# ScalarE's order in the attention stage, the source of the low part, the last head's banks, and the first masks

### What is the reference?

```python
# attention with decay: batch 2, heads 8, sequence 768, head_dim 64
for b in range(nb):                     # blocks; kv_state carries over
    intra = (qb @ kb^T * Dmask) @ vb
    inter = (qb * lam_pow) @ kv_state
    out[:, :, sl] = intra + inter
    kv_state = lam_block * kv_state + (kb * rev_pow)^T @ vb
x = out as (batch, seq, 512)
# token mixing, then a channel MLP
u = x + (relu(x^T @ w_tok1) @ w_tok2)^T;   x = u + relu(u @ w_ch1) @ w_ch2
# Fourier mixing, layer norm, a second channel MLP
u = x + real(fft(fft(x, axis=1), axis=2)); x = u + relu(norm(u) @ w_ch1') @ w_ch2'
```

### What was edited?

ScalarE does `decay_row` of head h+2 first, then the copies of head h, and `decay_k` of head h+2 after them (head 0 excepted); the copies to `t1h` and `t2h` move from heads 2 and 3 to heads 4 and 5. `xl` is computed from `u` instead of from the bank, so TensorE waits for the copies (`u_placed`) and not for `xl`. The last head's output goes to banks 2 and 3 and waits for the masks to have read them. Three of the seven steps of head 1's mask move ahead of the states of head 0, and `decay_q(1)` behind the states of head 1.

```diff
+        def out_bank(h, b):
+            return (6 if h < H - 1 else 2) + b
...
             for h in range(H):
                 if h + 2 < H:
+                    decay_row(h + 2)
+                if h == 0:
                     decay_k(h + 2)
-                    decay_row(h + 2)
                 cols = slice(h * D, (h + 1) * D)
                 for b in range(B):
                     act.wait_ge(att_done, 2 * h + b + 1)
-                    o = bank[6 + b][:, 0:NC * D].rearrange("p (c e) -> p c e", c=NC)
+                    o = bank[out_bank(h, b)][:, 0:NC * D].rearrange("p (c e) -> p c e", c=NC)
                     copy(xh[:, NC * b:NC * (b + 1), cols], o)
                     copy(u[:, NC * b:NC * (b + 1), cols], o).then_inc(u_placed, 1)
-                if h == 2:
+                if 0 < h < H - 2:
+                    decay_k(h + 2)
+                if h == 4:
                     act.wait_ge(s_tokw, 32)
                     copy(t1h[:, :, :], t1raw[:, :, :])
-                if h == 3:
+                if h == 5:
                     copy(t2h[:, :, :], t2raw[:, :, :]).then_inc(tokh, 1)
...
                     dve.wait_ge(u_placed, 2 * h + b + 1)
-                    o = bank[6 + b][:, 0:NC * D].rearrange("p (c e) -> p c e", c=NC)
                     tiles = slice(NC * b, NC * (b + 1))
-                    minus(xl[:, tiles, cols], o, f(xh[:, tiles, cols])).then_inc(xl_ready, 1)
+                    minus(xl[:, tiles, cols], u[:, tiles, cols], f(xh[:, tiles, cols])).then_inc(xl_ready, 1)
...
             mask(0)
+            decay_mask(1, 0, 3)
             dve.wait_ge(pow_ready, 2)
             dve.wait_ge(warm_done, 1)
             states(0)
             decay_q(0)
-            decay_q(1)
-            decay_mask(1, 0, 7)
+            decay_mask(1, 3, 7)
             for h in range(1, H):
                 mask(h)
                 states(h)
+                if h == 1:
+                    decay_q(1)
                 x_lo(h - 1)
...
                 pe.wait_ge(qdec_ready, h + 1)
-                if h:
-                    pe.wait_ge(xl_ready, 2 * h)
+                if h == H - 1:
+                    pe.wait_ge(mask_done, 2 * H)
+                elif h:
+                    pe.wait_ge(u_placed, 2 * h)
...                                                     # both products of head h:
-                        mm(bank[6 + b][:, slot(c) * D:(slot(c) + 1) * D], ...
+                        mm(bank[out_bank(h, b)][:, slot(c) * D:(slot(c) + 1) * D], ...
```

More of the change, by code:

```diff
@@ L813, in _ @@
                         rows = slice(D * b, D * (b + 1))
-                        mm(bank[6 + b][:, slot(c) * D:(slot(c) + 1) * D], qdec[rows, h % 2, c, :],
+                        mm(bank[out_bank(h, b)][:, slot(c) * D:(slot(c) + 1) * D], qdec[rows, h % 2, c, :],
                            state[rows, h % 2, c - 1, :], start=(c == 1), stop=True, skip_group_check=True)
@@ L819, in _ @@
                             pe.wait_ge(mask_done, 2 * h + c // NA + 1)
-                        last = mm(bank[6 + b][:, slot(c) * D:(slot(c) + 1) * D], pt[:, h % 2, b, c, :],
+                        last = mm(bank[out_bank(h, b)][:, slot(c) * D:(slot(c) + 1) * D], pt[:, h % 2, b, c, :],
                                   vns[:, h % NI, c, D * b:D * (b + 1)], start=False, stop=True, skip_group_check=True)
```

### What does the profiler show before the change?

How to read it: one execution, slowest core, us unless ns; L and a number is a source line. 1 busy time by engine, 2 the same in 40 slices (tenths; PEclk the granted TensorE clock), 3 DMA queues, 4 the chain that set the end, 5 groups by cost and what they waited for, 6 DMA issues and landing times.

```text
span 624.9 us, 8498 instructions
## 1 busy us (share of the span) xinstructions
PE 611.8 (98%) x3516; PEld 556.6 (89%) x3516; DVE 284.4 (46%) x499; ACT 187.4 (30%) x333; POOL 66.9 (11%) x120
## 2 busy tenths in 40 slices
PE   8888899999999999999999999999999999999997
PEld 6888888899999999999998999999989999999996
DVE  6866444634333367234565842446532522222223
ACT  4565311233342233222222332222322222222220
POOL 7886000030000001000000200000000000000000
PEclk9888779999999999999999999999999999999999
DMA  8645022022133122111112112120221221112302
GB/s 315 239 163 203 1 101 68 1 88 85 35 106 102 67 69 68 35 44 58 68 35 67 44 59 68 35 68 34 68 68 67 68 68 61 42 66 67 135 1 102
DMA packets 24566, 49.04 MB, mean 78 GB/s; under 512 B 3020, under 2 KB 3920, under 8 KB 24528
## 3 DMA queue, kind: packets, MB, share of 16 engines
q1 hardware_dynamic: 23808, 46.69, 22.4%
q0 software_dynamic: 576, 1.72, 0.9%
q10 hardware_dynamic: 144, 0.10, 0.0%
HBM read 45.35 MB, written 3.15 MB: 78 GB/s over the span
## 4 chain that ended last, share of the span: by engine, by line
PE 91%; DVE 3%; DMA 3%; ACT 2%; SPq 1%; issue 0%; DVEq 0%; ACTq 0%
PE banks L762 28%; PE banks L761 28%; PE banks L760 28%; PE banks L820 4%; DMA vns<-vn_dram 3%; PE banks L826 2%; PE banks L814 1%; DVE u L612 1%; ACT lrow L303 1%; DVE qdec L509 0%; PE banks L783 0%; DVE dpad L476 0%; ACT kdec L303 0%; DVE xl L456 0%; ACT xh L303 0%
## 5 line engine op out<-in xcount | busy, mean ns | idle before, releaser
L762 PE MATMUL banks<-uth,wh 128*128 128x384 f32 x448 | 150.3, 336 | 0.0
L760 PE MATMUL banks<-uth,wl 128*128 128x384 f32 x448 | 150.3, 336 | 0.0
L761 PE MATMUL banks<-utl,wh 128*128 128x384 f32 x448 | 150.0, 335 | 0.0
L762 PE MATMUL banks<-wh,hh 128*128 128x512 f32 x336 | 132.0, 393 | 0.0
L761 PE MATMUL banks<-wl,hh 128*128 128x512 f32 x336 | 131.9, 393 | 0.0
L760 PE MATMUL banks<-wh,hl 128*128 128x512 f32 x336 | 131.6, 392 | 0.0
L456 DVE TENSOR_TENSOR wl<-raw,wh 128x1024 fp32r<-128x1024 f32 x56 | 68.4, 1224 | 128.5 <-ACT wh L303 128.2
L571 DVE SCALAR_TENSOR_TENSOR hl<-banks,hh 128x384 fp32r<-128x384 f32 x112 | 61.9, 556 | 92.1 <-ACT hh L423 92.1
L303 ACT ACTIVATE wh<-raw 128x1024 fp32r<-128x1024 f32 x56 | 59.2, 1059 | 139.2 <-PE banks L762 139.1
L423 ACT ACTIVATE hh<-banks 128x384 fp32r<-128x384 f32 x112 | 54.8, 491 | 141.2 <-PE banks L762 141.2
L760 PEld LDWEIGHTS banks<-uth,wl 128*128 128x128 f32 x448 | 84.1, 188 | 2.1
(11 more groups left out here) (154 smaller groups left out, 557.6 us busy)
## 6 DMA issues: line engine op xcount, KB each, us to landing
raw<-w1b_dram SPq DMA_DIRECT2D x32, 256.0 KB, 2.7
raw<-w2b_dram SPq DMA_DIRECT2D x32, 256.0 KB, 2.9
raw<-w1a_dram SPq DMA_DIRECT2D x24, 256.0 KB, 2.7
raw<-w2a_dram SPq DMA_DIRECT2D x24, 256.0 KB, 3.0
kTs<-kT_dram SPq DMA_DIRECT2D x8, 384.0 KB, 3.2
qTs<-qT_dram SPq DMA_DIRECT2D x8, 384.0 KB, 3.9
kns<-kn_dram SPq DMA_DIRECT2D x8, 384.0 KB, 4.7
vns<-vn_dram SPq DMA_DIRECT2D x8, 384.0 KB, 5.6
```

Source lines behind the costliest of these rows:

```text
L760: mm(o, ll, rh_, start=start, stop=False)
L761: mm(o, lh, rl_, start=False, stop=False)
L762: return mm(o, lh, rh_, start=False, stop=stop)
```

### What were the times without the change?

| what | value |
|---|---|
| device time, median of 3 | 626.91 us |
| the profiled execution's own time | 626.68 us |
| its span | 624.9 us |
| PE busy | 611.8 us (98% of the span) |
| DVE, ACT, POOL busy | 284.4, 187.4, 66.9 us |
| PE's idle time ahead of the inter-chunk products (L814), put down to `xl` | 6.4 us, in 4 of the 8 heads |
| one copy of a head's output of one batch to `xh`, to `u` | 484 ns, 487 ns mean |
| one `xl` subtraction, mean | 557 ns |
| GpSimd's masks of heads 2 to 7 | one about every 7.5 us, the last at 54.3 us |

### What did the forecast say?

TensorE bounds attention: head 0 ends at 18.7 us, six 7.0 us passes and one of 4.2 us save 17.6 us; token mixing's clock saves 2.2 us (607 us). With 2 us kept back: 609 us, range 604 to 617 us.

### Faster or slower?

The kernel now needs 2.5% less time.

| | before | after |
|---|---|---|
| device time, median of 4 runs each | 626.90 us | 610.97 us |
| the profiled execution: own time, span | 626.68, 624.9 us | 611.04, 609.2 us |
| granted clock, mean of the span | 0.973 | 0.992 |
| token mixing's first matmul starts at | 82.34 us | 68.86 us |

The ratio is 0.9753 (95% interval 0.9716 to 0.979): 15.9 us faster, inside the range that was given, near its middle.

The account below looks back on a forecast made before the run.

Parts of the forecast that it names:

- the range that was given: Device time of the changed kernel: between 604 and 617 us, around a predicted 609 us.
- TensorE waits for `xl`, because ScalarE does the keys and the row ahead of due copies: Attention's inter-chunk products: waits of 1.92 us in head 3, 6.4 us over four heads, gone after the change.
- A new wait of about 0.35 us ahead of the state products, and passes of 7.0 us: Steady attention pass: keys ready 1.9 us after the previous head, scores fill 1.61 us; pass totals 7.0 us.
- Half clock is a consequence of the waits, and goes with them: Intra-chunk products after waits: 5.38 us in head 7 against 2.89 us; full clock saves token mixing's start 2.2 us.
- The last head waits for nothing, since its banks are free: Last attention pass, head 7: no wait ahead of its products, so the pass takes 4.2 us.
- The three-deep ring of loads should just hold that pace; 2 us kept back for one stretch at half clock: Attention loads just keep up with 7.0 us passes; 2 us reserved for one clock fall, as small waits remain.
- The strongest way to the other side: Attention: clock falls in every head, passes of 12 us, ending near 632 us; slower was given a chance of 0.03.
- GpSimd's masks, one in 7.5 us, keep a lead: Attention masks on GpSimd: one in 7.5 us, with a lead, should just hold the 7.0 us pace.

### Why was the prediction right?

The main cause of the 15.9 us is ScalarE's order. Made alone in the kernel before, it brought 626.7 us to 613.5 us, 13.2 us; all the rest of the change without it brought 4.4 us (622.3 us). In the kernel before, ScalarE took a head's keys (0.94 us, waiting for a load) and its row of powers (2.34 us) ahead of copies that were already due, and TensorE waited for the low part behind those copies: 1.92 us in head 3 and 2.10 us in head 5. Behind each of these waits the clock fell to half.

Most of the gain is clock. From head 1 to token mixing, the products in the kernel before took 13.7 us longer at half clock than at full clock and those of the changed kernel 4.6 us, and token mixing's start gave back another 2.2 us: 11.3 us. The waits themselves went from 7.4 us (the four of 6.4 us and 1.0 us ahead of scores) to 3.1 us: 4.3 us. Together that is 15.6 us, beside 15.7 us between the spans. One share of it is not shown to be the change's doing: the fall in head 1, 3.1 us of product time. With the new order alone the two waits ahead of it still stood (1.09 and 0.75 us), and the clock did not fall.

The steps of the prediction, one by one:

- *TensorE waits for `xl`, because ScalarE does the keys and the row ahead of due copies; these waits go away.* They went: 6.4 us in four heads before, none between the heads after. The reason given holds for two of the four. With the new order alone those of heads 3 and 5 were gone, while 0.75 us in head 1 and 1.65 us in head 7 stayed: in head 1 VectorE came to the subtraction only after its masks and states (21.83 us), and ahead of head 7 ScalarE has no keys and no row to do. These two went with the rest of the change.
- *A new wait of about 0.35 us ahead of the state products, and passes of 7.0 us.* Right in kind, slightly high: 0.24 us, and 6.67 us from scores to scores in the two passes with that wait alone and no half clock.
- *Half clock is a consequence of the waits, and goes with them.* Right but for the one stretch told below, and the larger part of the gain. With the waits of the kernel before filled by idle matmuls, none removed, the clock stayed full in three of four runs and the time was 619.0 us, 7.7 us less. The other 8 us of distance to the changed kernel are waiting time that idle matmuls fill and do not shorten; some of them even ran past their waits.
- *The last head waits for nothing, since its banks are free.* Right: its products followed at once and took 2.89 us in place of 5.38 us. Putting the last head back into the old banks gave 614.3 us, but the wait seen there was GpSimd's, so the worth of the banks stays open.
- *The three-deep ring of loads should just hold that pace; 2 us kept back for one stretch at half clock.* This is the term that was mis-sized. The load of head 3 took 8.3 us from its first issue to its landing, where the same load before took 7.0 us; TensorE waited 1.44 us for the keys behind it, and the clock was at half from 30.0 us to about 40 us. That cost 1.2 us more wait than the 0.24 us of the other passes, and about 4.6 us in products at half clock (5.38 for 2.89, 2.93 for 1.61, 1.33 for 0.80 us and 0.3 us in the next): near 6 us, not 2. A load of head 6 that was late as well made another wait of 0.85 us, behind which the clock stood. The faster passes gave some of it back (6.35 us for head 1's, 6.67 us for two others, in place of 7.0 us), and so 609 us was forecast and 611.0 us measured: the errors partly cancelled, which is luck. With idle matmuls in the 1.44 us wait, two runs of four kept the clock full to the end and took 608.4 us.
- *Why that load came too late.* The other parts of the change brought it about: without head 1's two waits TensorE was through with head 3's scores at 26.51 us, and with the new order alone only at 28.69 us, well after that load had landed (25.2 us, 6.5 us after its first issue). The faster pace may also lengthen the load itself. In the four traced kernels that issued head 4's load from 25.0 to 25.6 us, head 3's was still under way and took 7.8 to 8.3 us; in the four that issued it at 27.2 us or later, 6.5 to 7.0 us. The loads of the other heads do not part so cleanly, so the cause of the longer load stays open.
- *The strongest way to the other side: the clock falls in every head, as every head now waits.* It did not. In every traced pass of these kernels in which a wait of 0.24 us was the only one, the clock was not seen to fall behind it. The price of this rival does not come out of its own terms either: head 0's end at 18.7 us, six passes of 12 us and a last one of 4.2 us end the stage at 94.9 us, 12.3 us later than before, which is 639 us and not near 632 us.
- *GpSimd's masks, one in 7.5 us, keep a lead.* They kept it here, with the half-clock stretch slowing the rest: head 7's mask was ready at 57.3 us and used at 60.2 us. In two profiled executions without that stretch VectorE had to wait for the mask, 0.82 us with the 1.44 us wait filled and 1.83 us with the last head back in the old banks.

The page TensorE: Matmul & The Clock Gate of the Trainium skill, section HAM oscillation — how this bites in real kernels, describes a kernel whose short bursts of matmuls are parted by waits for loads, and whose clock drops anew behind each of them; a schedule without those waits ran 1.70 times as fast. The trace before agrees: four waits, four stretches at half clock, and 7.7 us back from filling them alone.

### What carries over to other kernels?

In an engine's program order, put work whose input is not due yet behind work that another engine waits for: here that order alone brought 13 us of 627. Price a wait of TensorE by what follows it too: in a stage of short products, 7.4 us of waits came with 16 us of extra product time at half clock (13.7 and 2.2 us), and one wait of 1.44 us cost near 6 us with what followed it. When the tightest wait goes and the pace rises, look at once for the next two (here a load's landing, then GpSimd's pace), and give the range room for one of them.

### What did the runs show of the hardware that was not expected?

How long a wait may be before the clock falls is not one number. Behind waits of 1.44 us and more ahead of these products (1.44, 1.65 twice, 1.92, 2.09 and 2.10 us in four kernels) it fell every time. At the start of the launch it did not: 1.47 us ahead of head 0's scores, behind warm-up matmuls and with idle matmuls following, left it at 1.00 in two kernels. Behind shorter ones it went either way: with 1.09 us and then 0.75 us the clock stayed full in the kernel with the new order alone, with 1.00 us and then 0.75 us it fell in the kernel before, with 1.42 us and then 0.81 us it fell and with 0.84 us and then 0.81 us it stayed full in one execution of the kernel with the keys ahead of the copies, and single waits of 0.55, 0.78 and 1.07 us were followed by a fall while 0.85, 0.93 and 0.99 us were not. It also differs from run to run: with the keys put ahead of the copies the four runs of one kernel had mean clocks from 0.975 to 0.992 and took 620.4 to 612.5 us.

A VectorE operation with both inputs in SBUF can take much longer beside a long one of GpSimd. With the old order of ScalarE in the changed kernel, the three pieces of `qdec` took 4.59 us beside a `t1l` subtraction of 3.63 us on GpSimd; in the changed kernel, where that subtraction starts behind them, they took 1.09 us. The page GPSIMD Engine Reference of the Trainium skill, section 8. Key points, says that GpSimd shares its way to SBUF with VectorE and contends with VectorE instructions that have two SBUF inputs; the trace agrees, by 3.5 us. The change has a small price of the same kind. Rows of the groups by line of both kernels (busy us, mean ns), first before, then after:

```profile
L246 POOL TENSOR_TENSOR pwork<-dpool,lp 128x128 f32<-128x128 f32 x36 | 15.6, 432 | 2.8
L251 POOL TENSOR_TENSOR dpool<-pwork,dpool 128x128 f32<-128x128 f32 x30 | 14.6, 486 | 2.4
```

```profile
L250 POOL TENSOR_TENSOR pwork<-dpool,lp 128x128 f32<-128x128 f32 x36 | 17.2, 477 | 2.8
L255 POOL TENSOR_TENSOR dpool<-pwork,dpool 128x128 f32<-128x128 f32 x30 | 16.1, 537 | 2.4
...
L463 DVE TENSOR_TENSOR xl<-u,xh 128x384 fp32r<-128x384 f32 x16 | 10.3, 650 | 12.3 <-ACT u L307 12.3
```

The subtraction's mean went from 557 to 650 ns, and GpSimd's steps from 432 and 486 ns to 477 and 537 ns; the last mask was ready at 57.3 us instead of 54.3 us. The source of `xl` is only part of this. With ScalarE's order alone, and `xl` from the bank, the subtraction stayed at 556 ns, but GpSimd's steps took 457 and 503 ns and the last mask was ready at 55.2 us; with all the rest and the old order they took 464 and 513 ns, and it was ready at 56.8 us. How much of the rest is the source of `xl` no run isolates. That lead of GpSimd is what ran out in the executions without the half-clock stretch.
